# First norm on VectorE two chunks earlier, and a reordered last pair of each block, in a one-core attention and two-MLP kernel

### What is the reference?

```python
x = attention(q, k, v)                    # (2304, 512)
h = x @ w_in                              # first MLP, 2048 wide
x = (np.maximum(h, 0) + alpha * np.minimum(h, 0)) @ w_out
rms = np.sqrt(np.mean(x * x, axis=-1, keepdims=True) + 1e-06)
xn = x / rms * rms_g                      # norm ahead of the second MLP
g = xn @ w_gate                           # 1536 wide
out = (g / (1 + np.exp(-g)) * (xn @ w_val)) @ w_out
```

### What was edited?

For the first block, the three sums of squares move from GpSimd (nine instructions over thirds of the width) to VectorE (three over the full width of 768), and the chunks at which the norm's further steps and the splits stand move one to two up. TensorE's matmuls of that norm move from after `up` of chunk 6 to after `down` beside chunk 4. The load of the second pair of weights waits for a later chunk. In the second MLP, the first snapshot of each pair moves into the end of the pair before; in the last pair of a block but the last, the snapshot of step 2 goes ahead of the first silu, and the third `y_sum` and the first two go ahead of, or beside, the token and weight splits as shown.

```diff
-    SQ0, SUM0, MS0, ROOT0, RINV0, SCALE0 = 1, 4, 6, 6, (7, 8), (9, 9, 11, 11)
-    WHI0, WLO0 = (8, 9), (10, 12)
-    TOPS0 = {13: (0,), 14: (1, 2), 15: (3,)}
+    SQ0, SUM0, MS0, ROOT0, RINV0, SCALE0 = 1, 3, 4, 4, (5, 6), (7, 7, 8, 8)
+    WHI0, WLO0 = (7, 8), (9, 10)
+    TOPS0 = {11: (0,), 12: (1, 2), 13: (3,), 15: ()}
...
                 elif n == 1:
-                    sp.wait_ge(s_h, C1 * (NB1 - 1) + 10 + BEGUN)
-                    sp.wait_ge(s_g_used, C1 * (NB1 - 1) + 10 + BEGUN)
+                    sp.wait_ge(s_h, C1 * (NB1 - 1) + 14 + BEGUN)
+                    sp.wait_ge(s_g_used, C1 * (NB1 - 1) + 13 + BEGUN)
...
-            square_sums(0)
             weight_sums(0)
             token_sums(0)
...
             def norm_hi(i):
-                act.wait_ge(s_ss, 9 * i + 9)
+                act.wait_ge(*((s_ss, 9 * i) if i > 0 else (s_ss0, KT - 1)))
...
             def pair_end(n):
                 g_hi(n, 1)
                 silu_of(n, 2)
+                if n + 1 < NP:
+                    snapshot(n + 1, 0, 0, 0)
+                    snapshot(n + 1, 0, 0, 1)
                 g_hi(n, 0)
...
-                snapshot(n, 0, 0, 0)
-                snapshot(n, 0, 0, 1)
+                if n == 0:
+                    snapshot(0, 0, 0, 0)
+                    snapshot(0, 0, 0, 1)
+                if later_block:
+                    snapshot(n, 1, 2, 0)
+                    snapshot(n, 1, 2, 1)
                 silu_of(n, 0)
...
-                snapshot(n, 1, 2, 0)
-                snapshot(n, 1, 2, 1)
+                else:
+                    snapshot(n, 1, 2, 0)
+                    snapshot(n, 1, 2, 1)
...
+            def first_square_sums():
+                dve.wait_ge(s_sq, 1)
+                dve.tensor_tensor(ss[:, :], tf[:, 0, :], tf[:, 1, :], ALU.add).then_inc(s_ss0, 1)
+                dve.wait_ge(s_sq, 2)
+                for t in range(2, KT):
+                    dve.wait_ge(s_ss0, t - 1)
+                    dve.tensor_tensor(ss[:, :], ss[:, :], tf[:, t, :], ALU.add).then_inc(s_ss0, 1)
...
-                if later_block:
-                    token_lo(i + 1, 0)
-                    token_lo(i + 1, 1)
...
                 y_sums(0, 1)
+                if later_block:
+                    token_lo(i + 1, 0)
+                    token_lo(i + 1, 1)
+                    y_sums(2)
                 if more:
                     weight_lo(n + 1, 0)
-                y_sums(2)
+                if not later_block:
+                    y_sums(2)
...
+                    if last and c == MS0:
+                        norm_lo(0)
                     chunk_leaky(b, half, c)
...
-                        if c == SUM0 + 1:
-                            norm_lo(0)
+                        if c == SQ0 + 1:
+                            first_square_sums()
...
                     up(b, half, c)
-                    if last and c == MS0:
-                        norm(0)
                     run_steps(group, 2 * c + 1)
                     if c >= LAG1:
                         down(b, half, c - LAG1)
+                    if last and c == MS0:
+                        norm(0)
```

More of the change, by code:

```diff
@@ L269, in attention_into_two_mlps_kernel @@
         s_sq = sem("s_sq")
+        s_ss0 = sem("s_ss0")
         s_ss = sem("s_ss")
@@ L749, in square_sums @@
                         if t > 1:
-                            pool.wait_ge(s_ss, 9 * i + 3 * (t - 2) + j + 1)
+                            pool.wait_ge(s_ss, 9 * (i - 1) + 3 * (t - 2) + j + 1)
                         pool.tensor_tensor(ss[:, own], tf[:, 0, own] if t == 1 else ss[:, own], tf[:, t, own], ALU.add
```

### Where does the old version spend its time?

The page is one execution under the profiler, slowest core; times in us unless marked ns, Lnnn a source line. Parts: engine busy times, 40 slices in busy tenths (PEclk is TensorE's granted clock), DMA queues, the critical chain, the costliest instruction groups (busy, mean ns, idle before and its releaser), DMA issues.

```text
span 964.9 us, 19075 instructions
## 1 busy us (share of the span) xinstructions
PE 938.5 (97%) x6835; PEld 891.1 (92%) x6835; DVE 740.9 (77%) x1187; ACT 477.7 (50%) x971; POOL 276.2 (29%) x299
## 2 busy tenths in 40 slices
PE   8889999999999999999999899998999999999998
PEld 7789999999999999999999899997999998999997
DVE  6888896776966769757648877898967898966665
ACT  6656544443444444444454756445556446544441
POOL 4556320002100021000044463255363274323200
PEclk9999999999999999999999999999999999999999
DMA  8861431103312033120041322221622221422201
GB/s 165 233 158 33 91 60 32 40 11 93 62 33 51 13 70 87 21 50 3 14 135 44 102 78 65 68 82 48 199 84 70 81 81 48 140 87 67 65 22 66
DMA packets 157263, 71.24 MB, mean 74 GB/s; under 512 B 92900, under 2 KB 146680, under 8 KB 157176
## 3 DMA queue, kind: packets, MB, share of 16 engines
q1 hardware_dynamic: 153032, 69.03, 26.7%
q10 hardware_dynamic: 4144, 1.03, 0.7%
HBM read 60.60 MB, written 9.44 MB: 73 GB/s over the span
## 4 chain that ended last, share of the span: by engine, by line
PE 82%; DVE 10%; issue 4%; ACT 2%; POOL 1%; DMA 0%; DVEq 0%; SPq 0%; POOLq 0%; ACTq 0%
PE banks L1545 23%; PE banks L1492 18%; PE banks L1478 17%; PE banks L1602 14%; PE banks L1459 2%; PE banks L1443 2%; DVE pos L1172 1%; PE banks L1435 1%; PE banks L1430 1%; DVE g1lo L1179 1%; PE banks L1572 1%; PE banks L1447 1%; PE banks L1464 1%; DVE tops_front L1207 1%; DVE wst L1212 1%
## 5 line engine op out<-in xcount | busy, mean ns | idle before, releaser
L1602 PE MATMUL banks<-wo,g 128*128 128x512 f32 x648 | 155.8, 393 | 3.1 <-DVE yacc L1266 3.1
L1545 PE MATMUL banks<-tops_front,wst 128*128 128x384 f32 x864 | 153.7, 335 | 1.4 <-ACT snap L921 1.4
L1545 PEld LDWEIGHTS banks<-tops_front,wst 128*128 128x128 f32 x864 | 149.9, 188 | 2.3 <-ACT snap L921 2.3
L1602 PEld LDWEIGHTS banks<-wo,g 128*128 128x128 f32 x648 | 120.3, 188 | 29.6 <-DVE yacc L1266 6.3
L1478 PE MATMUL banks<-xhi,W_front 128*128 128x288 f32 x640 | 142.7, 300 | 3.8 <-DVE xbuf L1154 1.8
L1492 PE MATMUL banks<-g1hi,W_front 128*128 128x288 f32 x640 | 144.9, 302 | 0.0
L1172 DVE SCALAR_TENSOR_TENSOR pos<-neg,coef,pos 128x288 f32<-128x288 f32 x128 | 74.8, 585 | 74.0 <-ACT neg L861 73.0
L1545 PE MATMUL banks<-tops_back,wst 128*128 128x384 f32 x648 | 118.8, 336 | 0.0
L1545 PEld LDWEIGHTS banks<-tops_back,wst 128*128 128x128 f32 x648 | 114.0, 188 | 2.8
L860 ACT ACTIVATE pos<-banks 128x288 f32<-128x288 f32 x128 | 52.0, 406 | 129.2 <-PE banks L1478 129.0
L1478 PEld LDWEIGHTS banks<-xhi,W_front 128*128 128x128 f32 x640 | 108.7, 191 | 5.4 <-DVE xbuf L1154 1.9
(11 more groups left out here) (156 smaller groups left out, 1852.3 us busy)
## 6 DMA issues: line engine op xcount, KB each, us to landing
wst_raw<-in_moe_w_gate_dram SPq DMA_DIRECT2D x36, 256.0 KB, 3.4
wst_raw<-in_moe_w_val_dram SPq DMA_DIRECT2D x36, 256.0 KB, 4.3
wo_raw<-in_moe_w_out_dram SPq DMA_DIRECT2D x36, 256.0 KB, 4.6
x_scratch<-xbuf SPq DMA_DIRECT2D x8, 576.0 KB, 3.6
xn<-x_scratch SPq DMA_DIRECT2D x3, 1536.0 KB, 7.1
out_dram<-yacc SPq DMA_DIRECT2D x18, 256.0 KB, 2.0
vwin<-in_v_dram SPq DMA_DIRECT2D x90, 51.0 KB
W_raw<-in_moe_w_in_dram SPq DMA_DIRECT2D x16, 256.0 KB, 5.3
```

Of the source, the lines that this page charges most:

```text
L1545: last = pe.matmul(bank[:, 0:TH], w, x, start=starts and t + j == 0, stop=(t == 1 and j == 2), skip_group_check=not starts)
L1602: last = pe.matmul(y_b[r % 2][:, :], g, wo[n % 2][:, c, w, :], start=(c == 0 and j == 0), stop=(c == 1 and j == 2))
```

### What were the times without the change?

| what | before |
|---|---|
| median of 3 runs | 965.95 us |
| the profiled execution's own time | 966.67 us |
| its span | 964.9 us |
| TensorE (PE) busy | 938.5 us, 97% |
| VectorE (DVE) busy | 740.9 us, 77% |
| ScalarE (ACT) busy | 477.7 us, 50% |
| GpSimd (POOL) busy | 276.2 us, 29% |
| granted TensorE clock, mean | 0.996 |
| share of PE in the chain that ended last | 82% |
| share of DVE in that chain | 10% |

### What was predicted before the run?

It took TensorE, busy for 97% of the span, to bound the kernel; 2.3 us from the block ends and 0.4 us from the last half block made 2.7 us off 965.95, or 963.2 us, range 961.0 to 965.3.

### Faster or slower?

Run time stayed within half a per cent, up by 0.31%.

| what | before | after |
|---|---|---|
| median | 965.92 us (22 runs) | 969.04 us (22 runs) |
| lowest to highest | 963.83 to 969.76 us | 966.21 to 974.39 us |
| ratio after to before | | 1.0031, 95% interval 1.002 to 1.0042 |
| the profiled execution's own time | 966.67 us | 969.62 us |
| its span | 964.9 us | 967.6 us |

What follows compares the result with a forecast made beforehand.

Steps and rivals of the forecast that it cites:

- That TensorE bounds the kernel and only its idle time can be won: Whole kernel: TensorE is busy for 97% of the span; idle time where the change acts is 7.8 us at most.
- That the sums and the norm cost about 2.5 us early: Last half block, first MLP: new stalls of about 1.4 us for chunk 2's low part, 1.1 us for the norm's matmuls.
- That the earlier splits give back the 3.3 us at the end, less some contention: Late in the last half block: earlier splits give back 3.3 us; after 2.5 us of early stalls, net gain 0.4 us.
- the term for contention: Last half block: some contention on VectorE remains, given no size of its own, within a net gain of 0.4 us.
- That the block ends give 2.3 us: Ends of the second MLP's first two blocks: 4.5 us of waits removed, less 2.2 us of new waits.
- The way to the other side: Early stalls 4 us, late 2 us, block ends give only 1.4 us: 967.3 us; slower by over 0.2% had 0.07.

### Why was the prediction wrong?

The main cause of the outcome is a pair of losses in the last half block of the first MLP that outweigh what the change gave back there. Moving the sums of squares onto VectorE put 2.9 us of work in front of the low part of chunk 2, on which TensorE waits; with the earlier norm this costs 2.15 us of new waits. And the two weight splits, moved into neighbouring chunks and stretched by GpSimd's sums over the first block's tokens beside them, cost 3.38 us of late waits, which replace 3.29 us of others that the change took out. In sum TensorE's waits there went from 3.29 to 5.53 us, and the half block takes 59.53 us for 57.07.

- **That TensorE bounds the kernel and only its idle time can be won** held. Over eight kernels the half block's length less TensorE's waits in it was 53.4 to 54.0 us.
- **That the sums and the norm cost about 2.5 us early** held, a little oversized: 1.37 us in chunk 2 (forecast 1.4) and 0.78 us at the norm (forecast 1.1). With the sums alone moved to VectorE, the same wait of 1.37 us arose and the half block became 1.56 us longer; with two of the three sums cut to 32 columns that wait was gone. The 0.78 us stayed then, and were absent where the norm kept its old place, so they belong to the earlier place of the norm.
- **That the earlier splits give back the 3.3 us at the end, less some contention**, is the step that failed. Its sum (3.3 less 2.5, net 0.4) leaves about 0.4 us for contention on VectorE; the late waits that hang on it came to 3.38 us, and the stage lost 2.46 us where 0.4 us of gain was booked. The old late waits did go. The larger part of them, 2.66 of 3.29 us, had stood behind token splits that took 1.5 us beside GpSimd's sums over the second pair of weights; in the kernel after these sums come later, the token splits ahead of them take 0.95 us, and no wait follows them. Those waits stood in all three kernels with the old places of the weight load and the token splits, and in none of the five with the new ones; which of the two moves took them out was not tried. But two new waits of 1.69 us came in their place. The two weight splits now stood in neighbouring chunks, with GpSimd's sums over the first block's tokens beside both: each split took 2.84 us, as it had before (2.85), and now each short operation between them about 1.25 us too. With GpSimd's token sums cut to 16 columns (which leaves most of them out), and nothing else changed, the split took 2.0 us and the short operations 0.44 to 0.50 us, the late waits went from 3.38 us to none, and the kernel ran in 964.4 us against 966.6 us for the kernel before. With only the second split moved one chunk later, past the token sums, half of the late waits went (1.67 us left). Without that contention the late waits would have gone to nothing, as the 3.3 us had it; the term for contention was put far too low.
- The Trainium skill (SBUF — State Buffer, sections Who interferes with whom and Summary: rules for kernel authors) says that a VectorE instruction with two SBUF inputs contends with a GpSimd instruction that reads SBUF, and that the second of the two to issue is blocked until the first finishes. The trace agrees with the first half: all the slowed VectorE operations read two SBUF tiles, beside GpSimd sums of up to 1.98 us each (two in 3.96 us). How long one hold-up lasts the trace doesn't show; an operation became about 0.8 us longer.
- **That the block ends give 2.3 us** was mis-sized, and the measured times don't settle it. The mechanism held in part: the 1.4 us of waits for snapshots vanished, and the fourth output sum, behind the weight split, became the new wait (1.38 us at the first end in the kernel after, 1.1 us forecast). At the second end that wait was 1.05 us. But further waits came behind it, so that the waits after the half block summed to 4.0 us with the whole change and 5.3 us with the second MLP's part alone, against 4.5 us before. That part alone measured 0.9991 of the kernel before, with an interval from 0.27% faster to 0.1% slower, and in single traces the time from the half block's end on was between 0.96 us shorter and 0.69 us longer than before.
- **The way to the other side** that I priced at 967.3 us, with early stalls of 4 us, late ones of 2 us and a gain of 1.4 us at the block ends, had the right direction but not the right terms: the early stalls were 2.15 us, the late ones 3.38 us, and the waits after the half block fell by 0.5 us (4.5 to 4.0). Its early term was too high, its late term too low and its gain at the block ends too high.

What stays open: the medians differ by 3.1 us, while the traces give 2.46 us in the half block, 0.25 us outside the span, and at most 0.96 us back at the block ends, 1.75 to 2.7 us in all. The lower part of this lies just under, the upper part inside the interval of 1.9 to 4.1 us, and no run assigns the rest. The granted clock is part of what moves such medians: of 35 executions of the kernel before taken beside the experiments, the 13 with a mean clock of 0.998 or more took 965.8 us on average, the 9 with 0.994 or less 969.7 us. Another 1.20 us arose ahead of the half block in the profiled execution of the kernel after, where the granted clock was at its lower level, 0.50, for 3.4 us, but in none of the five other kernels with parts of its first-MLP change.

### What carries over to other kernels?

An operation moved from a helper engine to one that feeds TensorE delays the next operand behind it by its length less the slack, however early its own result is needed (here 2.9 us of sums, 1.37 us of wait); look first at the operand that stands behind it. When a wait is put down to an engine that seems slow, compare the duration of its single operations with the same operations elsewhere in the trace. Where they are stretched (here 1.25 us for 0.45), find what the neighbour engine does at that moment, at the old place and at the new one: a move can take one collision out and make another cost more. And an equal sum of waits before and after does not mean equal waits; see which operand each one stands for.

### What did the runs show of the hardware that I had not expected?

Short VectorE operations suffer most beside GpSimd's token sums: a 128x288 one went from 0.44 to 1.24 us, nearly threefold, a 128x1792 one from 2.0 to 2.84 us, so that each is stretched by about 0.8 us at either length. Beside GpSimd's weight sums (operations of 128x256) the stretch was smaller, 0.53 to 0.54 us, again at two lengths: 0.95 to 1.49 us for 128x768 and 0.45 to 0.98 us for 128x288. An operation with one input was not stretched: the reciprocal over 128x384 took 2.54 us beside GpSimd's weight sums (at 510.17 us in the kernel after) and 2.54 us with GpSimd idle (at 512.45 us before). And the profiled execution's own time exceeds its span by 1.96 to 2.02 us in all six kernels in which VectorE adds the first squares, with a semaphore of its own for them, and by 1.75 to 1.77 us in the two kernels without; over all executions the median differences are 2.0 and 1.8 us. What makes the difference was not tried.
